# Gate logits taken from the products and folded gate weights, with the token routing moved beside the last x2 tiles

**Profiler page.** One profiled execution on the slowest core, in us unless ns is written; L12 is line 12 of the kernel. 1 busy time (PEld: TensorE's weight loads), 2 busy tenths in 40 slices (PEclk: granted clock), 3 DMA queues, 4 the chain that ended last, 5 costly groups with the idle time before them and its releaser, 6 DMA issues. The chain is left out here.

```text
span 1021.0 us, 20668 instructions
## 1 busy us (share of the span) xinstructions
PE 950.2 (93%) x6821; PEld 754.6 (74%) x6822; DVE 475.4 (47%) x1093; ACT 447.1 (44%) x877; POOL 306.7 (30%) x359
## 2 busy tenths in 40 slices
PE   4999799999999999999999999998289999999996
PEld 1555466666666668999999999997277887788874
DVE  6988577777777765412121212112862315511123
ACT  7666477777777754221121212122253425522233
POOL 0000367676766761111120202021312222221121
PEclk9999899999999999999999999999599999999998
DMA  6742644526245114000000000310092515611111
GB/s 210 229 155 108 193 100 123 134 57 183 65 95 157 32 54 126 12 22 11 21 10 21 0 31 0 147 49 31 11 343 80 183 41 187 200 52 41 42 37 31
DMA packets 109795, 92.42 MB, mean 91 GB/s; under 512 B 66684, under 2 KB 84220, under 8 KB 109758
## 3 DMA queue, kind: packets, MB, share of 16 engines
q1 hardware_dynamic: 106238, 81.19, 25.9%
q0 software_dynamic: 3520, 10.75, 3.3%
HBM read 71.58 MB, written 21.12 MB: 91 GB/s over the span
## 5 line engine op out<-in xcount | busy, mean ns | idle before, releaser
L487 POOL TENSOR_TENSOR prob<-t,rinv 128x576 f32<-128x576 f32 x128 | 144.2, 1148 | 188.5 <-DVE rinv L598 183.5
L825 POOL TENSOR_TENSOR hlo<-prod,hhi 128x384 fp32r<-128x384 f32 x48 | 49.1, 1024 | 255.5 <-ACT hhi L844 255.5
L575 DVE CUSTOM_DVE_ANT_1 t<-psS,bias_t 128x576 f32<-128x576 f32 x144 | 104.7, 763 | 28.7 <-PE psS L643 15.4
L516 ACT ACTIVATE t<-t,tmin 128x576 f32<-128x576 f32 x144 | 110.0, 767 | 5.7 <-DVE tmin L575 4.2
L883 DVE TENSOR_TENSOR prod<-left,psS 128x384 f32<-128x384 f32 x48 | 26.6, 555 | 157.2 <-PE psS L936 157.2
L1296 DVE TENSOR_TENSOR htl<-psTO,hth 128x512 fp32r<-128x512 f32 x42 | 29.0, 691 | 146.6 <-ACT hth L1174 146.6
L643 PE MATMUL psS<-k,q 64*128 64x288 f32 x512 | 82.7, 440 | 3.6 <-DVE tmin L575 2.8
L936 PE MATMUL psS<-xhi,whi 128*128 128x384 f32 x384 | 83.2, 337 | 2.2 <-DVE xhi L870 2.2
L936 PE MATMUL psS<-xhi,wlo 128*128 128x384 f32 x384 | 82.8, 336 | 0.0
L936 PE MATMUL psS<-xlo,whi 128*128 128x384 f32 x384 | 82.1, 335 | 0.0
L705 PE MATMUL psTO<-pt,vraw 128*64 128x320 f32 (+1 forms) x512 | 79.3, 421 | 1.7 <-ACT xT L532 0.7
(11 more groups left out here) (187 smaller groups left out, 1897.6 us busy)
## 6 DMA issues: line engine op xcount, KB each, us to landing
xT<-in_moe_w SPq DMA_DIRECT2D x56, 512.0 KB, 5.6
bias_scratch<-bias_t SPq DMA_DIRECT2D x12, 886.5 KB, 4.5
qraw<-in_q SPq DMA_DIRECT2D x64, 128.0 KB, 2.3
bias_t<-bias_scratch SPq DMA_DIRECT2D x16, 288.0 KB, 3.5
x_scratch<-x SPq DMA_DIRECT2D x18, 256.0 KB, 2.0
kraw<-in_k SPq DMA_DIRECT2D x32, 128.0 KB, 2.2
vraw<-in_v SPq DMA_DIRECT2D x32, 128.0 KB, 2.2
bias_t<-bias_scratch SPq DMA_DIRECT2D x16, 256.0 KB, 4.0
```

Of the source, the lines that this page charges most:

```text
L487: pool.tensor_tensor(prob[:, w, e * S:(e + 1) * S], t[:, w, e, :], rinv[:, w, e:e + 1].broadcast_to([P, S]), ALU.mult).then_inc(normed, 1)
L516: act.activation(t[:, w, e, :], t[:, w, e, :], ACT.Exp, bias=tmin[:, w, e:e + 1], scale=-1.0, accum_out=rsum[:, w, e:e + 1]).then_inc(expe ...
L575: dve.tensor_tensor_reduce(out=t[:, w, e, :].rearrange("p (j a) -> p a j", a=2), in0=psS[:, e, :].rearrange("p (a j) -> p a j", a=2)[:, :, ...
L825: pool.tensor_tensor(hlo[:, f, :], prod[:, f % 2, :], hhi[:, f, :].bitcast(F32), ALU.subtract).then_inc(h_lo, 1)
```

**Starting point.**

| what | value |
|---|---|
| median of three runs | 1023.21 us (1021.36 to 1023.26) |
| profiled execution, its own time and span | 1022.79 us, span 1021.0 us |
| TensorE (matmul) busy | 950.2 us, 93% |
| VectorE busy | 475.4 us, 47% |
| ScalarE busy | 447.1 us, 44% |
| TensorE busy from 480 to 690 us (bilinear stage) | 210.00 of 210.00 us |
| TensorE busy from 690 to 730 us (its end, and routing) | 23.59 of 40.00 us, granted clock 0.78 |
| TensorE busy from 730 to 745 us (start of the experts) | 9.42 of 15.00 us, granted clock 0.69 |
| TensorE busy from 100 to 125 us (start of attention) | 17.82 of 25.00 us, granted clock 0.86 |

**Task.**

```
x  = attention(q, k, v, relative-position bias)        # 4 batches, 8 heads, 576 rows, 64 wide -> 2304 tokens x 512
h  = ((x @ w1) * (x @ w2)) @ w3                        # 1024 wide
x2 = h @ w_out                                         # 2304 x 512
logits = x2 @ w_gate                                   # 8 experts
e_idx = argmax(logits)
eom = sigmoid(x2 @ w_output_gate)
for each expert e, for its tokens:
    out = softmax(logits)[e_idx] * eom[e] * (relu(x2 @ w1[e]) @ w2[e])
```

**Modification.** The weights `w3o` times both gates (`g2`, 1024 x 16) are made once, at the start of attention, by transposing the float32 `w3o` (saved by ScalarE in the bias stage) and multiplying by the gates. Each chunk then makes its logits, transposed, from the products `hhi` and `hlo` and from `g2` in hi and lo parts: 16 matmuls with 384 columns, and three small ones that add the parts and turn them back. This stands in the middle of the chunk's first x2 tile. The transposes of x2 and the gate matmuls on x2 are gone. x2 is copied out by ScalarE instead of VectorE. The routing moves into the last chunk: the first 15 tiles of tokens are chosen during its products, the rest beside its last two x2 tiles, and the running counts of the last three tiles go by three adds rather than scans. The split of the first expert's weights moves into the same stretch; its target shares the room of the bilinear weights. In attention, the scores of the shared query tile are issued ahead of the next pair's transposes.

```diff
 # bias stage, ScalarE
             def split_w3o(mt):
                 act.wait_ge(w3o_mm, mt + 1)
+                act.wait_ge(wo_lo, KF)
+                act.activation(wout[:, mt, :], psO[:, mt % 2, :], ACT.Copy).then_inc(a.w3o_raw, 1)
                 act.activation(a.w3o_hi[:, mt, :], psO[:, mt % 2, :], ACT.Copy).then_inc(w3o_hi_ok, 1)
...
 # attention stage, TensorE
-                    if qt == 1 and not last:
-                        pe.wait_ge(qk_in[1 - par], ((n + 1) // 2 + 1) * 16 * QK_LOADS)
-                        pe.wait_ge(biased, (n * QT + qt + 2) * 2 + 2)
-                        hold(pe, a.passed)
-                        prep(n + 1, 1 - par, 0)
-                    if qt < QT - 3 or not last:
+                    if qt == 1:
+                        pe.wait_ge(biased, (n * QT + qt + 2) * 2 + 1)
+                        for e in range(2):
+                            scores(*later(n, par, qt, 3), e)
+                        if not last:
+                            pe.wait_ge(qk_in[1 - par], ((n + 1) // 2 + 1) * 16 * QK_LOADS)
+                            pe.wait_ge(biased, (n * QT + qt + 2) * 2 + 2)
+                            hold(pe, a.passed)
+                            prep(n + 1, 1 - par, 0)
+                    elif qt < QT - 3 or not last:
...
+            def turn_w3o(mt):
+                if mt >= 2:
+                    pe.wait_ge((g2_even, g2_odd)[mt % 2], mt // 2)
+                for k in range(KD):
+                    last = pe.transpose(a.psTO[:, mt % 2, k * P:(k + 1) * P], w3o_raw[:, mt, k * P:(k + 1) * P], a.ident[:, :])
+                last.then_inc(g2_tr, 1)
+            def w3o_gates(mt):
+                pe.wait_ge((g2_even, g2_odd)[mt % 2], mt // 2 + 1)
+                for k in range(KD):
+                    last = pe.matmul(psO[:, mt * 2 * NE:(mt + 1) * 2 * NE], w3ot[:, mt, k * P:(k + 1) * P], a.gates[:, k, :], start=(k == 0), stop=(k == KD - 1))
+                if mt == KF - 1:
+                    last.then_inc(g2_mm, 1)
...
+            pe.wait_ge(a.w3o_raw, KF)
+            pe.wait_ge(a.g_in, 32)
+            turn_w3o(0)
+            turn_w3o(1)
+            first_scores(0)
+            for mt in (2, 3):
+                turn_w3o(mt)
+                w3o_gates(mt - 2)
+            first_scores(1)
...
 # bilinear stage, ScalarE: x2 is copied here; in the last chunk also the expert's weights
+                act.activation(lt[:, :], psLT, ACT.Copy).then_inc(lt_ok, 1)
                 for s in range(CT):
-                    if not (first and s < 1):
-                        x2_turned(ch * CT + s - 1, (s - 1) % CT)
+                    v = ch * CT + s
+                    if last and s == 0:
+                        split_expert(range(2, 4))
+                    act.wait_ge(x2_mm, v + 1)
+                    if not first:
+                        act.wait_ge(x2_out[s], 16 * ch)
+                    act.activation(x2[:, s, :], psX[:, s % 2, :], ACT.Copy).then_inc(x2_ok, 1)
+                    if last and s == 0:
+                        split_expert(range(4, PIECES))
+                    if last and s == 1:
+                        act.wait_ge(r_cnt, 1)
+                        act.activation(R.sg[:, :, :], lgv[:, 1], ACT.Exp, scale=-1.0).then_inc(r_ex, 1)
+                        act.activation(R.dif[:, :, :], R.dif[:, :, :], ACT.Exp).then_inc(r_ex, 1)
...
 # bilinear stage, VectorE
+                    if last and f == 2:
+                        choose(0, OLD)
+                        for e in range(NE):
+                            step = dve.tensor_tensor_scan(R.run[:, e, 0:OLD], R.ones_t[:, 0:OLD], R.hot[:, e, 0:OLD], 0.0, ALU.mult, ALU.add)
...
+            def route():
+                dve.wait_ge(lg_ok, NCH)
+                choose(OLD, NT)
+                for t in range(OLD, NT):
+                    link(dve.tensor_tensor(R.run[:, :, t], R.run[:, :, t - 1], R.hot[:, :, t], ALU.add))
+                dve.sem_inc(r_cnt, 1)
...
 # bilinear stage, TensorE
+            def logits(ch, first=False):
+                for h in (hhi, hlo):
+                    if h is hlo:
+                        pe.wait_ge(h_lo, ch * KF + KF)
+                    for f in range(KF):
+                        last = pe.matmul(psLT, a.g2[:, f, :], h[:, f, :], start=(h is hhi and f == 0), stop=(h is hlo and f == KF - 1))
+                last.then_inc(lt_mm, 1)
+            def sums(ch, first=False):
+                for s in range(CT):
+                    last = pe.matmul(psL[:, s * 2 * NE:(s + 1) * 2 * NE], lt[:, s * P:(s + 1) * P], a.sel[:, :], start=True, stop=True)
+                last.then_inc(lg, 1)
...
+                ALL, HALF = 3 * KF, 3 * KF // 2
+                part(ch, 0, 0, HALF, first)
+                logits(ch, first)
+                part(ch, 0, HALF, ALL, first)
+                sums(ch, first)
+                part(ch, 1, 0, HALF, first)
+                if last:
+                    pe.wait_ge(r_cnt, 1)
+                    pe.matmul(psBefore, R.tri[:, :], R.run[:, :, NT - 1], start=True, stop=True).then_inc(r_mm, 1)
+                    pe.matmul(psAll, R.ones[:, :], R.run[:, :, NT - 1], start=True, stop=True).then_inc(r_mm, 1)
+                part(ch, 1, HALF, ALL, first)
+                part(ch, 2, 0, ALL, first)
...
-            turn(NT - 1, CT - 1)
-            for v in (NT - 2, NT - 1):
-                gate(v, v % CT)
```

More of the change, by code:

```diff
@@ L147, in _ @@
             sp.dma_start(w2c[:, :], by_row(a.w2, H)).then_inc(w2_in, 16)
+            for i, w in enumerate((a.moe2_w_gate, a.moe2_w_output_gate)):
+                sp.dma_start(a.gates[:, :, i * NE:(i + 1) * NE], w.rearrange("(t p) n -> p t n", p=P)).then_inc(a.g_in, 16)
             sp.dma_start(wout[:, :, :], a.moe_w_out.rearrange("(t p) n -> p t n", p=P)).then_inc(wo_in, 16)
@@ L546, in pair, with turned_w3o @@
                         out(n - DONE[qt][0], DONE[qt][1])
+            def turned_w3o(mt):
+                act.wait_ge(g2_tr, mt + 1)
+                act.activation(w3ot[:, mt, :], a.psTO[:, mt % 2, :], ACT.Copy).then_inc(g2_even, 1)
             for e in range(2):
                 prep_up(0, 0, e, room=e)
-            for qt in range(2):
-                for e in range(2):
-                    exp(0, 0, qt, e)
+            turned_w3o(0)
+            turned_w3o(2)
+            for e in range(2):
+                exp(0, 0, 0, e)
+            turned_w3o(4)
+            for e in range(2):
+                exp(0, 0, 1, e)
+            turned_w3o(6)
+            act.wait_ge(g2_mm, 1)
+            act.activation(a.g2raw[:, :], psO[:, 0:KF * 2 * NE], ACT.Copy).then_inc(g2_ok, 1)
             run_pairs(act, pair)
@@ L610, in pair, with turned_w3o @@
                         prep_low(n + 1, 1 - par, qt - 1)
+            def turned_w3o(mt):
+                dve.wait_ge(g2_tr, mt + 1)
+                dve.tensor_copy(w3ot[:, mt, :], a.psTO[:, mt % 2, :]).then_inc(g2_odd, 1)
             for e in range(2):
                 prep_low(0, 0, e, room=e)
-            for qt in range(2):
-                for e in range(2):
-                    add_bias(0, 0, qt, e, first=True)
+            turned_w3o(1)
+            for e in range(2):
+                add_bias(0, 0, 0, e, first=True)
+            turned_w3o(3)
+            for e in range(2):
+                add_bias(0, 0, 1, e, first=True)
+            turned_w3o(5)
             sums(0, 0, 0)
+            turned_w3o(7)
             run_pairs(dve, pair)
@@ L725, in pair @@
                         prep(n + 1, 1 - par, 1)
+                    if first and not back:
+                        pe.wait_ge(g2_ok, 1)
                     if not (first and back):
                         mix(n - back, 1 - par if back else par, grp, tiles)
-                    if qt == 1 and not last:
-                        pe.wait_ge(qk_in[1 - par], ((n + 1) // 2 + 1) * 16 * QK_LOADS)
-                        pe.wait_ge(biased, (n * QT + qt + 2) * 2 + 2)
-                        hold(pe, a.passed)
-                        prep(n + 1, 1 - par, 0)
-                    if qt < QT - 3 or not last:
+                    if qt == 1:
+                        pe.wait_ge(biased, (n * QT + qt + 2) * 2 + 1)
+                        for e in range(2):
+                            scores(*later(n, par, qt, 3), e)
[5 more added lines that the diff above has]
+                    elif qt < QT - 3 or not last:
                         for e in range(2):
@@ L752, in _ @@
                     scores(0, 0, qt, e)
+            pe.wait_ge(qk_in[0], 16 * QK_LOADS)
+            for e in range(2):
+                prep(0, 0, e, room=e)
+            pe.wait_ge(a.w3o_raw, KF)
[7 more added lines that the diff above has]
+            first_scores(1)
+            for mt in (4, 5):
+                turn_w3o(mt)
+                w3o_gates(mt - 2)
+            first_scores(2)
+            for mt in (6, 7):
+                turn_w3o(mt)
+                w3o_gates(mt - 2)
+            for mt in (6, 7):
+                w3o_gates(mt)
```

(151 more changed lines are left out.)

268 lines of the change are left out of this document (128 added, 140 removed).

**Predicted.** TensorE was taken to bound the bilinear stage, and a serial VectorE chain of 22.4 us the time from there to the experts. Sum: 1023.2 - 21 - 2 + 8 - 6 = 1002.2 us; predicted 1002 us, between 994 and 1011 us.

**After the run.** The edit saved 1.2% of the run time.

The changed kernel took 1010.24 us, median of four runs (1006.99 to 1011.85); the kernel before took 1022.62 us beside it. The ratio is 0.9876, 95% interval 0.985 to 0.9903: faster by 12.4 us, inside the predicted range, with a gain of 12 us where 21 us were forecast.

The account below looks back on a forecast made before the run.

Parts of the forecast that it names:

- 21 and 2 us gained, 8 us paid: Forecast terms: gather about 21 us earlier, six chunks save about 2 us, attention's start and bias stage cost 8 us.
- The chain of 22.4 us: Between bilinear stage and experts: one serial VectorE chain, first routing operation to gather's transfer, 22.4 us, scans 7.2 us.
- the routing beside x2 costs TensorE nothing: Last chunk: nearly all the chain leaves the path, running beside two x2 tiles of 5.55 us each.
- the gather start 21 us earlier: After the last products: old tail about 4 us and most of the 22.4 us chain go, so about 21 us earlier.
- Those 5 us: Last products to gather: copy and store of the last tile and the change of stage, estimated at 5 us.
- Chunks: 2 us forecast: Each chunk: 3.7 us of transposes with gates go, 3.4 us of matmuls come; six chunks save about 2 us.
- Start of attention: 8 us forecast: Attention's start: about 7 us paid for transposes and gates, another 1 us for ScalarE's extra copies in the bias stage.
- 9.9 us of TensorE less idle time: Attention's start: eight transposes with gates, 9.9 us of TensorE; idle time takes perhaps 3 us, about 7 us paid.
- Scores: 6 us forecast: Attention: shared tile's scores issued first fill 15 waits for the bias, 10.9 us; part comes back, 6 us counted.
- The rival, 1031 us: Splits and copies delay last chunk, gather awaits store: routing gives 5 us, start and bias cost 15, scores nothing; slower 0.04.

**Why the prediction was right on the side and too high on the gain.**

**The main cause.** The change gained 12.4 us (1010.24 against 1022.62 us). The new order of the scores, those of the shared query tile issued ahead of the next pair's transposes, carries the larger part: with the old order put back the changed kernel took 1017.72 us, 7.5 us more (about 6 us by the ratios). The folded gates and the moved routing together carry what is left, about 5 us, after paying for the gate weights at the start of attention. The forecast gave these two 15 us (21 and 2 us gained, 8 us paid).

GpSimd's splits (the subtractions that make the low part of the first expert's weights) hold up VectorE in both kernels. Given to VectorE, they made the kernel before 4.7 us faster (1017.87 us) and the changed kernel 4.2 us faster (1006.01 us). So the kernel before with two small edits, the order of the scores and the splits, gains as much as the whole change: 11.8 us (1009.77 against 1021.53 us). It doesn't follow that the rest of the change is worth nothing: with the splits off GpSimd, the changed kernel gains 16.6 us.

**The chain of 22.4 us was sized right and read wrong.** The prediction took the time from the first routing operation (711.63 us) to the gather (733.98 us) as VectorE's work, the scans 7.2 us of it, which only overlap could hide. About 8 us were not work: the eight scans, which make the running counts, took 9.08 us while GpSimd split weights, and 0.81 us once GpSimd did not. The Trainium skill, "SBUF — State Buffer", section "Who interferes with whom", says that a VectorE instruction with two inputs in SBUF contends with a GpSimd instruction that reads SBUF, and calls the contention for the ports that the two share an exclusive lock. By that rule the scans, which read two tensors in SBUF, would end with GpSimd's splits; the trace agrees (723.06 and 722.92 us).

**The step that failed: that the routing beside x2 costs TensorE nothing.** The prediction had the gather start 21 us earlier, with 5 us from the last products to it. Those 5 us were nearly right (715.01 to 720.40 us), though what the first expert waits for there is VectorE's weights of the tokens (718.52 to 722.50 us) and not the gather; and the gap from the last products to the first expert's first matmul fell by 21.7 us (34.2 to 12.5 us). But the last products ended 8.1 us later (706.90 to 715.01 us), of which the prediction knew only the logits. From the first x2 matmul of the last chunk to the first expert the gain is 14.1 us (53.3 to 39.1 us); the timed runs leave about 11 us for it (12.4 us, less 7.5 us of the scores, plus 6.2 us paid at the start), an estimate. Most of what was lost went to a wait that the change made. The two count matmuls stand in the middle of the second x2 tile, and TensorE takes its program in order; VectorE was late with the counts, because GpSimd's splits, moved along with the routing, held up two small operations of the choice of experts, `pick` and `hot`, which took 2.33 and 2.04 us. TensorE waited 3.86 us, and ran behind that at a granted clock of 0.54. With those splits on VectorE the two operations took 0.18 us each, the wait was gone, the stretch from the first logit matmul to the last product was 5.7 us shorter (18.2 against 23.9 us), and the kernel took 1006.01 us, 4.2 us less. This is what held up the scans, in a second place. The reduction between the two took 0.19 us with GpSimd at work; the same section of the Trainium skill says that on this chip reductions never contend, and the trace agrees.

**What the overlap itself was worth.** With the choice for the last three tiles and all that follows it held wholly behind the last products, the changed kernel took 1011.79 us, 1.6 us more, with overlapping intervals. That is not the worth of the overlap, since this run also keeps `pick` and `hot` clear of GpSimd's splits: they took 0.18 us each. Against the changed kernel with its splits off GpSimd, 1006.01 us, where they are clear as well, it is 5.8 us slower, with intervals that just touch. In the traces the way from the first x2 matmul of the last chunk to the first expert is 34.4 us with the overlap and without the delay, 42.0 us with neither, and 39.1 us with both. So the overlap is worth about 6 us by these medians, and GpSimd's splits took most of that back. What the earlier choice of fifteen tiles and the earlier logits are worth by themselves was not tried; with GpSimd idle the rest of the routing takes 11.6 us, from 710.53 to 722.10 us.

**Chunks: 2 us forecast, none measured.** In each chunk the prediction set 3.4 us of new matmuls (logits) against 3.7 us of old ones (transposes and gates), which left 0.3 us. From one place in a chunk to the same place in the next, TensorE takes 53.82 us (439.78 to 493.60) where it took 53.72 us (438.30 to 492.02). The term was within its error and should have been zero.

**Start of attention: 8 us forecast, 6.2 us measured.** The first transpose of the first pair's probabilities moved from 117.99 to 124.16 us; in other kernels with the old start it lies between 117.99 and 119.48 us. The sum from 9.9 us of TensorE less idle time was sound.

**Scores: 6 us forecast, 7.5 us measured.** Filling the 15 waits for the bias, 10.9 us in all, with work already at hand was right, and by the medians less came back elsewhere than was allowed for. In the traces the start's 6.2 us and the order's gain leave the bilinear stage starting 1.1 us earlier (386.47 to 385.37 us).

**Slower was the way it did not go.** The rival, 1031 us, named the right mechanism, splits that hold up the last chunk, but let them leave 5 us of the routing's 21 us where they cost 4.2 us, and gave the scores nothing.

**What was luck.** The time lies 0.8 us inside the upper end of the range, 1011 us, and one of the four runs lies beyond it (1011.85 us). The side was right for the reasons given; that the time fell within the range owes more to its width than to the sum, whose largest term, 21 us, came to 11 to 14 us.

What stays open: the single steps at the first expert (a late second gather, a clock of 0.50) move by 2 to 3 us between these kernels, and none of them was tried by itself. Medians and ratios differ by up to 1.3 us for a single edit, and its gain is known no closer than that.

**What to carry to other kernels.**

Before work is moved to hide a long chain, look at whether its operations take longer than others of their size in the same trace; if they end together with another engine's instructions, the cheap remedy is to move the other engine's work. Do this before judging an overlap, since such a delay can hide most of what the overlap is worth. When a chain is moved beside a stream of matmuls, each matmul that reads its result sits at a fixed place in TensorE's program and turns lateness of the chain into idle TensorE; a place further back in the same stream, not tried here, would leave the chain more time. A reorder that fills many short waits, here 15 of 0.7 us, can be worth more than a large restructuring.

**What was not expected of the hardware.**

Eight scans of 128x18 took 0.81 us or 9.08 us, by whether GpSimd was reading SBUF beside them. An operation on 24 elements per partition took 2.33 us beside GpSimd and 0.18 us without it, while a reduction on the same data took 0.19 us beside GpSimd and 0.20 us without it.

The granted clock at the first expert's first matmuls was 0.50 in the changed kernel and 1.00 in the kernel before (741 to 744 us); the first eight matmuls took 3.57 us against 1.97 us from start to start. Ahead of them TensorE had idled 5.47 us, worked 3.3 us and idled 1.62 us in the changed kernel, and idled 3.97 us, worked 3.3 us and idled 1.61 us in the kernel before. The length of the idle time does not decide it: in the changed kernel with the old order of the scores TensorE idled 5.46 us, worked 3.3 us and idled 1.62 us, the clock was 1.00 (735.3 to 737.3 us) and the eight matmuls took 1.96 us. What does stays open.
